# Moving two blocks of the first unit's MLP one slot earlier, and reordering the first stage's weights

**Profiler page.** The page is one execution under the profiler, slowest core; times in us unless marked ns, Lnnn a source line. Parts: engine busy times, 40 slices in busy tenths (PEclk is TensorE's granted clock), DMA queues, the critical chain, the costliest instruction groups (busy, mean ns, idle before and its releaser), DMA issues.

```text
span 1108.5 us, 36371 instructions
## 1 busy us (share of the span) xinstructions
PE 1068.2 (96%) x15964; PEld 830.0 (75%) x15964; DVE 552.8 (50%) x1041; ACT 631.1 (57%) x1217; POOL 417.8 (38%) x295
## 2 busy tenths in 40 slices
PE   3679999999999999999999999999999999999998
PEld 1458999999999999999999999964444444444443
DVE  7888666666666666666666653453221212212211
ACT  5877677777777777777777765464332323333322
POOL 4126766666666666666666650000000000000000
PEclk9889999999999999999999999999999999999999
DMA  4331111111111111111111000440100000010000
GB/s 144 96 107 42 32 31 32 31 31 31 31 32 31 31 32 31 32 32 32 31 32 32 17 18 10 157 145 8 45 13 29 29 24 34 1 58 1 28 2 29
DMA packets 40364, 44.47 MB, mean 40 GB/s; under 512 B 6032, under 2 KB 34320, under 8 KB 39824
## 3 DMA queue, kind: packets, MB, share of 16 engines
q1 hardware_dynamic: 40208, 42.15, 12.7%
HBM read 32.70 MB, written 9.44 MB: 38 GB/s over the span
## 4 chain that ended last, share of the span: by engine, by line
PE 91%; DVE 2%; issue 2%; ACT 2%; POOL 2%; DMA 0%; SPq 0%; DVEq 0%; ACTq 0%; POOLq 0%
PE bank L1370 25%; PE bank L1410 17%; PE bank L1425 16%; PE bank L1383 13%; PE bank L1250 3%; PE bank L1294 3%; PE bank L1278 3%; PE bank L1292 2%; PE bank L1334 1%; PE bank L1330 1%; PE bank L1341 1%; PE bank L1311 1%; PE bank L1230 1%; POOL Noff L700 1%; PE bank L1321 1%
## 5 line engine op out<-in xcount | busy, mean ns | idle before, releaser
L700 POOL TENSOR_TENSOR Noff<-NA_hi,const 128x1024 f16<-128x1024 f16 (+1 forms) x127 | 228.2, 1811 | 109.5 <-ACT NA_hi L756 109.5
L1181 DVE TENSOR_TENSOR g_lo<-gg,g_hi 128x512 f16<-128x512 f32 x96 | 66.4, 692 | 258.7 <-ACT gg L923 258.6
L920 ACT ACTIVATE g_hi<-bank 128x512 f16<-128x512 f32 x96 | 57.3, 597 | 234.9 <-PE bank L1410 234.9
L1370 PE MATMUL bank<-xT_hi,wg_hi 128*128 128x128 f16 x864 | 157.8, 219 | 0.0
L1370 PE MATMUL bank<-xT_lo,wg_hi 128*128 128x128 f16 x864 | 157.6, 219 | 0.0
L1370 PE MATMUL bank<-xT_hi,wg_lo 128*128 128x128 f16 x864 | 157.6, 219 | 0.0
L1370 PE MATMUL bank<-xT_hi,wv_hi 128*128 128x128 f16 x864 | 156.3, 219 | 0.8 <-DVE hid_lo L1126 0.8
L1383 PE MATMUL bank<-hid_hi,wo_hi 128*128 128x128 f16 x864 | 156.3, 219 | 0.2 <-DVE hid_lo L1126 0.2
L1370 PE MATMUL bank<-xT_lo,wv_hi 128*128 128x128 f16 x864 | 156.3, 219 | 0.0
L1370 PE MATMUL bank<-xT_hi,wv_lo 128*128 128x128 f16 x864 | 156.2, 219 | 0.0
L1383 PE MATMUL bank<-hid_lo,wo_hi 128*128 128x128 f16 x864 | 156.1, 219 | 0.0
(11 more groups left out here) (157 smaller groups left out, 2959.1 us busy)
## 6 DMA issues: line engine op xcount, KB each, us to landing
stage<-w_out SPq DMA_DIRECT2D x7, 768.0 KB, 4.8
k_raw<-k_tok SPq DMA_DIRECT2D x24, 192.0 KB, 2.4
q_raw<-q_col SPq DMA_DIRECT2D x48, 96.0 KB, 2.9
v_raw<-v_tok SPq DMA_DIRECT2D x24, 192.0 KB, 2.8
x_col<-x2T SPq DMA_DIRECT2D x24, 192.0 KB, 2.1
xt<-x_col SPq DMA_DIRECT2D x6, 768.0 KB, 4.4
out_col<-ot SPq DMA_DIRECT2D x5, 768.0 KB, 3.5
stage<-w_in SPq DMA_DIRECT2D x3, 1024.0 KB, 5.2
```

What stands on the lines that cost most here:

```text
L700: nc.gpsimd.tensor_tensor(Noff[:, u.par, level % 2, hs, :], NA_hi[:, u.tri, hs, 0, :], mask, ALU.mult).then_inc(s_pm, 1)
L920: nc.scalar.activation(g_hi[:, x.f % 4, :], HB[x.f % 4][:, :], ACT.Mish, scale=1.0 / W_SCALE).then_inc(s_ghi, 1)
L1181: nc.vector.tensor_tensor(g_lo[:, x.f % 4, :], gg[:, x.f % 2, :], g_hi[:, x.f % 4, :], ALU.subtract).then_inc(s_glo, 1)
L1370: mm = nc.tensor.matmul(out[:, m * P:(m + 1) * P], w[:, k, f * P:(f + 1) * P], x[:, u.par, k, :], start=(k == 0 and i == 0), stop=(k == KT ...
```

**Old kernel.**

| | before |
|---|---|
| median of 3 runs | 1109.76 us (1109.13 to 1110.28) |
| the profiled execution's own time | 1110.32 us |
| its span in the profile | 1108.5 us |
| TensorE matmul (PE) busy | 1068.2 us, 96% |
| VectorE (DVE) busy | 552.8 us, 50% |
| ScalarE (ACT) busy | 631.1 us, 57% |
| GpSimd (POOL) busy | 417.8 us, 38% |
| mean granted TensorE clock | 0.994 |

**Task.**

```python
for t in range(S):                       # S = 768, state is 48 x 48 per head
    y[:, :, t] = einsum('bhd,bhde->bhe', q[:, :, t], state)
    v_old = einsum('bhde,bhd->bhe', state, kt)
    state = state + bt * einsum('bhd,bhe->bhde', kt, vt - v_old)
# MLP 1
xn = x / sqrt(mean(x * x) + 1e-6) * rms_g
out = (silu(xn @ w_gate) * (xn @ w_val)) @ w_out
# MLP 2
h = x @ w_in
out = (h * tanh(log1p(exp(h)))) @ w_out
```

**Change tried.** Slot -1 gets blocks G0 and V0 of unit 0, at 0.72 to 1.0 of the slot; slot 0 keeps G1, V1, O0, G2 and V2. In slot -1 the chain, norm and xT of unit 0 get earlier stretches (CHAIN_AT). The weights of the gate and value products are staged by blocks of 512 columns over all rows instead of by 128 rows over all columns, in the order g0 v0 g1 v1 o0 g2 v2 o1 o2, and TensorE waits for each block by itself instead of for all 21 steps. The steps per slot change from 7, 8, 6, 6 (slots -3 to 0) to 7, 5, 5, 7 and 3 more in slot 1, in the front fifth of that slot.

```diff
--- before.py
+++ after.py
@@ -111,6 +111,7 @@
 
 MLP = ["O1", "G0", "V0", "O2", "G1", "V1", "O0", "G2", "V2"]
 PIECES = 6
+FIRST_MLP = ["G0", "V0"]
 MLP_STEPS = [f"{block}{n}" for block in MLP for n in range(PIECES)]
 
 
@@ -134,6 +135,10 @@
 
 def mlp_order(v, units):
 
+    if v.c == -1:
+        return [(block, Unit(0)) for block in FIRST_MLP]
+    if v.c == 0:
+        return [(block, v) for block in MLP if block not in FIRST_MLP + ["O1", "O2"]]
     return [(block, v.back(1) if block in ("O1", "O2") else v) for block in MLP
             if 0 <= (v.c - 1 if block in ("O1", "O2") else v.c) < units]
 
@@ -150,6 +155,8 @@
            "keys": (4, PREP[2:], 0.265, 0.305), "query": (4, QUERY, 0.5, 0.94)}
 FIRST_EXTRA = 0.45
 FIRST_AT = {"prep": (0.52, 0.56), "eps": (0.52, 0.56), "keys": (0.68, 0.74)}
+CHAIN_AT = {"chain": (0.0, 0.4), "norm": (0.4, 0.58), "xT": (0.6, 0.64), "mlp": (0.72, 1.0)}
+LAST_EXTRA = 0.2
 AHEAD = 4
 KEEP_WARM = 1
 DVE_LEAD = 0.02
@@ -189,10 +196,13 @@
             work = [(step, u) for step in steps] if 0 <= u.c < units else []
         if v.c == -FIRST_AHEAD:
             start, end = FIRST_AT.get(name, (start, end))
+        if v.c == -1:
+            start, end = CHAIN_AT.get(name, (start, end))
         shift = start - (lead if name == "inv" else 0.0)
         at += [(shift + (end - start) * (i + 0.5) / len(work), n, name, step, u) for i, (step, u) in enumerate(work)]
     begin = FIRST_EXTRA if v.c == -FIRST_AHEAD else 0.0
-    at += [(begin + (1 - begin) * (i + 0.5) / len(extra), len(STREAMS), name, step, None) for i, (name, step) in enumerate(extra)]
+    scale = LAST_EXTRA if v.c == 1 else 1 - begin
+    at += [(begin + scale * (i + 0.5) / len(extra), len(STREAMS), name, step, None) for i, (name, step) in enumerate(extra)]
     for _, _, name, step, u in sorted(at, key=lambda e: e[:2]):
         body[name](step, u)
 
@@ -473,20 +483,25 @@
             eng.wait_ge(sems[u.c % len(sems)], (u.c // len(sems) + 1) * 16 * loads)
 
         W_SPLIT = 3
-        W_CHUNKS = [("g", k) for k in range(KT)] + [("v", k) for k in range(KT)] + [("o", c) for c in range(CH)]
-
-        def weight_parts(kind, k):
-            if kind == "g":
-                return wg_hi[:, k, :], wg_lo[:, k, :]
-            if kind == "v":
-                return wv_hi[:, k, :], wv_lo[:, k, :]
-            rows = slice(FT * k, FT * (k + 1))
-            return wo_hi[:, rows, :].rearrange("p t n -> p (t n)"), wo_lo[:, rows, :].rearrange("p t n -> p (t n)")
+        W_CHUNKS = [("g", 0), ("v", 0), ("g", 1), ("v", 1), ("o", 0), ("g", 2), ("v", 2), ("o", 1), ("o", 2)]
+
+        def w_chunk_split(kind, j):
+            return W_SPLIT * (W_CHUNKS.index((kind, j)) + 1)
+
+        def weight_parts(kind, j, i):
+
+            cols = slice(i * DFF // W_SPLIT, (i + 1) * DFF // W_SPLIT)
+            if kind == "g" or kind == "v":
+                hi, lo = (wg_hi, wg_lo) if kind == "g" else (wv_hi, wv_lo)
+                block = slice(j * DFF // CH, (j + 1) * DFF // CH)
+                return hi[:, i, block], lo[:, i, block], cols, g_col[:, i:i + 1]
+            rows = slice(FT * j, FT * (j + 1))
+            return (wo_hi[:, rows, :].rearrange("p t n -> p (t n)")[:, cols], wo_lo[:, rows, :].rearrange("p t n -> p (t n)")[:, cols],
+                    cols, O_SCALE)
 
         W_STEPS = [("weights", (n, i)) for n in range(len(W_CHUNKS)) for i in range(W_SPLIT)]
-        W_BEHIND = 21
         EYES = [("diagonal", level) for level in range(4, LEVELS + 1)]
-        SET_UP = {-3: W_STEPS[:7], -2: EYES + W_STEPS[7:15], -1: W_STEPS[15:W_BEHIND], 0: W_STEPS[W_BEHIND:]}
+        SET_UP = {-3: W_STEPS[:7], -2: EYES + W_STEPS[7:12], -1: W_STEPS[12:17], 0: W_STEPS[17:24], 1: W_STEPS[24:]}
         X_SPLIT = (6, 8, 10)
         W2_T = 4
         W2_CHUNKS = [("i", k) for k in range(KT)] + [("o", c) for c in range(F2 // W2_T)]
@@ -577,8 +592,8 @@
                     src = w_out.rearrange("(c t p) n -> c p t n", t=FT, p=P)[k]
                     dst = stage[:, n % 2, :].rearrange("p (t n) -> p t n", t=FT)
                 else:
-                    src = (w_gate if kind == "g" else w_val)[k * P:(k + 1) * P, :]
-                    dst = stage[:, n % 2, :]
+                    src = (w_gate if kind == "g" else w_val).rearrange("(i p) n -> p i n", p=P)[:, :, k * DFF // CH:(k + 1) * DFF // CH]
+                    dst = stage[:, n % 2, :].rearrange("p (i n) -> p i n", i=KT)
                 sp.dma_start(dst, src).then_inc(s_stage[n % 2], 16)
 
             load_k(Unit(0))
@@ -593,7 +608,7 @@
             load_q(Unit(1))
             load_v(Unit(0))
             load_v(Unit(1))
-            W_LOADS = {-3: (2,), -2: (3, 4, 5), -1: (6, 7), 0: (8,)}
+            W_LOADS = {-3: (2,), -2: (3, 4), -1: (5, 6), 0: (7, 8)}
             for c in range(-3, UNITS - 1):
                 if 2 <= c + 2 < UNITS:
                     load_v(Unit(c + 2))
@@ -872,11 +887,8 @@
             def weights(step, _):
                 n, i = step
                 act.wait_ge(s_stage[n % 2], 16 * (n // 2 + 1))
-                cols = slice(i * DFF // W_SPLIT, (i + 1) * DFF // W_SPLIT)
-                kind, k = W_CHUNKS[n]
-                hi, _ = weight_parts(kind, k)
-                scale = O_SCALE if kind == "o" else g_col[:, k:k + 1]
-                nc.scalar.activation(hi[:, cols], stage[:, n % 2, cols], ACT.Copy, scale=scale).then_inc(s_whi, 1)
+                hi, _, cols, scale = weight_parts(*W_CHUNKS[n], i)
+                nc.scalar.activation(hi, stage[:, n % 2, cols], ACT.Copy, scale=scale).then_inc(s_whi, 1)
 
             def split_x(t, k):
                 loads = t.c // 2 + 1
@@ -1128,11 +1140,8 @@
             def weights(step, _):
                 n, i = step
                 dve.wait_ge(s_whi, n * W_SPLIT + i + 1)
-                cols = slice(i * DFF // W_SPLIT, (i + 1) * DFF // W_SPLIT)
-                kind, k = W_CHUNKS[n]
-                hi, lo = weight_parts(kind, k)
-                scale = O_SCALE if kind == "o" else g_col[:, k:k + 1]
-                nc.vector.scalar_tensor_tensor(lo[:, cols], stage[:, n % 2, cols], scale, hi[:, cols], ALU.mult, ALU.subtract).then_inc(s_wlo, 1)
+                hi, lo, cols, scale = weight_parts(*W_CHUNKS[n], i)
+                nc.vector.scalar_tensor_tensor(lo, stage[:, n % 2, cols], scale, hi, ALU.mult, ALU.subtract).then_inc(s_wlo, 1)
 
             def split_x(t, k):
                 dve.wait_ge(s_xhi, t.count(KT, k + 1))
@@ -1361,8 +1370,8 @@
                             pe.wait_ge(s_xTd, u.count(1, 1))
                         if n:
                             pe.wait_ge(s_sil if block[0] == "G" else s_hlo, n)
-                        else:
-                            pe.wait_ge(s_wlo, W_BEHIND)
+                        if u.c == 0:
+                            pe.wait_ge(s_wlo, w_chunk_split(block[0].lower(), j))
                     for i in (2 * piece, 2 * piece + 1):
                         m, k = divmod(i, KT)
                         f = 4 * j + m
@@ -1373,7 +1382,7 @@
                     if piece == 0:
                         pe.wait_ge(s_hlo, n + 1)
                         if u.c == 0:
-                            pe.wait_ge(s_wlo, (2 * KT + j + 1) * W_SPLIT)
+                            pe.wait_ge(s_wlo, w_chunk_split("o", j))
                         if block == "O0" and u.c:
                             pe.wait_ge(s_x2a, u.c)
                     for i in (2 * piece, 2 * piece + 1):
```

**Outcome.** The edit cost 0.59% of the run time.

| | before | after |
|---|---|---|
| median | 1109.47 us (4 runs) | 1116.53 us (4 runs, 1115.48 to 1117.03) |
| ratio, with its 95% interval | 1 | 1.0059 [1.0046, 1.0071] |
| span in the profile | 1108.5 us | 1114.4 us |
| TensorE matmul busy | 1068.2 us | 1069.1 us |
| VectorE, ScalarE, GpSimd busy | 552.8, 631.1, 417.8 us | 555.3, 631.3, 419.2 us |

A forecast was written before the change was run, and what follows sets the result against it. The prediction held that in the fill, before the pipeline is full, matmul is not the bound and slot 0's first half runs near VectorE's pace. Its terms, -2.7 + 1.0 - 1.5 = -3.2 us, gave 1106.6 us, range 1102.6 to 1110.6.

The forecast's parts named there:

- -2.7 us in slot 0: Slot 0: two blocks of 36 matmuls (4.0 us) leave; its first half is near VectorE's pace, so 2.7 us gained.
- +1.0 us in slot -1: Slot -1: the two blocks arrive; TensorE idles 7.9 us from 55 to 85 us, mostly ahead of them; 1.0 us charged.
- -1.5 us for the weight steps: Slot -2: three weight-splitting steps leave, three reach slot 1 where VectorE has slack; 1.5 of their 2.0 us credited.
- a fourth thing put at nothing: Slot -1: unit 0's earlier chain and norm only make the two blocks ready in time; no term in the sum.
- The way to the other side that the prediction named: Chain stalls TensorE, blocks lengthen slot -1 by 4 us, thinner slot 0 draws lower clock: about 1112.5 us; slower, chance 0.12.

**Why the prediction was wrong: the two blocks were moved to where TensorE had no room, and the respread weight steps lengthened slot 0.**

The forecast was 3.2 us faster, to 1106.6 us. The kernel became slower: 1116.53 against 1109.47 us, ratio 1.0059 [1.0046, 1.0071]. The change has two halves: blocks G0 and V0 with unit 0's chain, norm and xT go one slot earlier (the move), and the weight steps per slot go from 7, 8, 6, 6 to 7, 5, 5, 7, 3 (the spread). The prediction's sum was -2.7 us in slot 0, +1.0 us in slot -1 and -1.5 us for the weight steps. All three terms missed, and so did a fourth thing put at nothing. A slot is measured here from its first product to that of the next slot, in the profiled executions.

**The main cause: the move of the two blocks, worth +4.1 us alone.** With the weight steps per slot put back and only the move left, the kernel took 1113.72 us; with neither half, 1109.59 us, the time of before. The prediction charged slot -1 with 1.0 us for the blocks, because TensorE idled 7.9 us between 55 and 85 us. This is the step that failed most. The runs show 3.7 us: with unit 0's chain early but the blocks still in slot 0 that slot is 26.92 us long, with the blocks 30.64 us. That is nearly their full 4.0 us. The blocks stand at the end of the slot, where TensorE is then busy 6.91 of 6.91 us; without them it was busy 5.87 of the last 6.91. The idle time counted as room lay ahead, in waits of products of the inversion and chain that precede the blocks in TensorE's order, and it is still there with the blocks: 8.2 us of idle time in the slot without them, 8.0 us with them. The slot's end also holds unused warming matmuls. With the seven that stand between the blocks taken out, the kernel with the move alone went from a ratio of 1.0034 to 1.0020, 1.6 us (the intervals overlap at their edges), and in the profile the stretch from the first block to the slot's end became 1.3 us shorter, the length of the six that stand in it. The prediction had seen that most of the idle time lay ahead of the blocks and still charged only a quarter of their price.

**Slot 0 gives back 1.2 us, not 2.7.** Without the two blocks it goes from 27.04 to 25.83 us although TensorE has 4.0 us less to do. Its front was already at VectorE's pace: in the kernel with the move alone VectorE is busy 8.88 of 9 us between 88 and 97 us, and TensorE 6.95. Removing matmul there leaves TensorE waiting. In the changed kernel, where the spread is added, slot 0 gives nothing: 30.73 us with the spread alone, 31.52 us with both. What takes the 1.2 us away there was not separated; of these kernels only the one with both halves has a low clock in that slot.

**The early chain, priced at nothing, costs about 0.9 us.** Alone it took 1110.46 us, ratio 1.0008 [0.9999, 1.0018]; slot -1 grows from 26.01 to 26.92 us. By the medians this is not told apart from zero. The three pieces of the move add up from the slots: +0.9 +3.7 -1.2, and +0.6 us in slot 1, make +4.0, against 4.1 us by the medians.

**The spread of the weight steps costs 2.0 us where 1.5 us were credited.** Alone it took 1111.59 us, ratio 1.0021 [1.0012, 1.0030]. The gain that the forecast expected is there and larger than forecast, 1.0 us in slot -2 and 1.6 us in slot -1, but slot 0 pays 3.7 us and slot 1 pays 1.1 us. The forecast took a step at 0.66 us wherever it runs, and looked for slack in VectorE's busy share. The second half of slot 0 has four steps either way, but with the spread alone they take 2.29, 2.16, 1.69 and 1.08 us, and with the steps spread as before 0.73, 1.52, 0.81 and 1.13 us. GpSimd is busy all through that half in both kernels. What differs is when a step begins: all eight end 0.54 to 0.56 us after the end of the GpSimd instruction that ran when they began, so a step that begins early in a 2.13 us product is long and one that begins near its end is short. VectorE works in order, so the matrix Pm that TensorE waits for stands behind a long step (1.3 us of wait with the spread alone), and the first block of slot 1, O1, now waits for the last step of slot 0 (1.2 us with the spread alone, 1.5 us with both). These waits fit the 2.3 us by which that half is longer; the other 1.4 us of slot 0 lie in its first half, where one weight step more runs. This is read from the traces: no run separated the long steps from the later need of O1, and the starts of the steps follow from all that runs before them, so how much of the 3.7 us belongs to the counts per slot as such stays open.

The Trainium skill's page "SBUF — State Buffer", section "SBUF: two separate sides", says that VectorE and GpSimd share one pair of ports, which an instruction of VectorE with two SBUF inputs and one of GpSimd that reads SBUF take in turn, each for its whole length. By that rule the steps (staging buffer and hi part, both in SBUF) should stretch and instructions that read a bank should not. The trace agrees: the steps end 0.54 to 0.56 us after GpSimd's instructions, as above, while hid_lo, which reads a bank (a result of TensorE) and one SBUF tile, takes 0.68 us in the middle of a GpSimd product of 2.59 us, between steps of 2.16 and 1.69 us.

**The way to the other side that the prediction named** had two parts: the chain stalls TensorE in slot -1 and the blocks simply lengthen it by 4 us, and a thinner slot 0 draws a lower clock, for 1112.5 us. The lengthening is what happened, but through the full end of the slot (3.7 us) more than through the chain (0.9 us). The lower clock was also seen (0.50 from 91 to 97 us of the changed kernel, behind waits of TensorE of 1.3 and 1.1 us), but it is not what makes the kernel slow: the move alone and the spread alone have the clock 1.00 in slot 0 and cost 4.1 and 2.0 us. With 15 extra matmuls that hold the clock at 1.00 there, the changed kernel still took 1116.01 us: a product that VectorE waits for came 1.5 us earlier, and only 0.6 us of it was left at the end of slot 0, as TensorE then waited longer for GpSimd. Those matmuls cost time themselves, so the price of the low clock alone is not measured; the two halves apart leave about 1 us for it (7.1 less 4.1 and 2.0). The named 1112.5 us was still 4 us short; with the prediction's own terms, 4.0 - 2.7, it would be 1111.1 us, and nothing in it lets the spread cost anything.

**What held.** The steady part did not change, the difference of slots -2 to 1 (5.9 us in the profiles) reached the end in full, and the layout by blocks of columns cost nothing (1109.59 us, ratio 1.0000 [0.9991, 1.0010]).

**What to carry to other kernels.**

Idle time of an engine is room only for work that stands ahead of the waits in its order: before moving work, read the busy share of the exact stretch it will stand in, with what already stands there, such as warming matmuls whose results nobody uses. Moving a side job off a busy slot is a gain only if it is cheap where it lands; look at how long the same instruction takes beside what the other engines do there, and how much that varies with its start, and at who stands behind it in order. Where a low clock follows waits of TensorE, ask first what the next engine would wait for if TensorE were faster there.

**What the runs showed of the hardware that was not expected.**

The same VectorE instruction, 128 x 512 with both inputs in SBUF, took from 0.68 to 2.49 us (fastest and slowest of the nine wo_lo steps of the changed kernel). Beside GpSimd its duration was set by its start: in the second half of slot 0, in the kernel with the spread alone and in the one with the steps as before, each weight step ended 0.54 to 0.56 us after the GpSimd instruction that ran when it began. Doubling TensorE's clock over 6 us of a slot (0.50 to 1.00) with 3.2 us of extra matmuls moved the total by 0.5 us, less than the spread of the runs. And seven 128 x 512 matmuls whose results nobody reads, 1.5 us by their length, cost 1.6 us where they stood among the two blocks; no run took them out of the kernel before, so what they cost there is not shown.
